# The decay angle of a gated linear attention by VectorE's reciprocal of the signed real part, with orders written out further and constants loaded first

## What was changed

im/re is formed with a reciprocal on VectorE of the signed real part plus a tiny number (safe_re, inv_re, t). The half turn for a negative real part is made by one operation (half) from the sign and a row of alternating 0.5 and -0.5. The names r, s, sgn and h2 on VectorE and abs_re and ln_re on ScalarE go. The written-out orders reach to the end of unit 3 in place of unit 1, with the start times of units 5 and 6 set anew, and the load of the three constants stands first in FIRST_SP in place of behind the first weights and q, k.

```diff
@@ -52,9 +52,8 @@
 W_SLOTS, W2_SLOTS = 6, 3
 W_ORDER = [0, 1, 8, 2, 9, 3, 10, 4, 11, 5, 12, 6, 13, 7, 14, 15]
 
-DVE_OPS = ["r", "t", "s", "sq", "sgn", "h1", "h2", "mc", "pscan", "wrap1", "wrap2", "pcarry", "lscan", "clamp", "lcarry",
-           "least", "bad", "qd", "kd", "qc", "qs", "kc", "ks"]
-ACT_OPS = ["abs_re", "ln_re", "inv_re", "sq_re", "sq_im", "atan", "ln_w", "inv_mag", "ln_eps", "exp_up", "exp_down", "abs_turn", "cos", "sin"]
+DVE_OPS = ["half", "inv_re", "t", "sq", "h1", "mc", "pscan", "wrap1", "wrap2", "pcarry", "lscan", "clamp", "lcarry", "least", "bad", "qd", "kd", "qc", "qs", "kc", "ks"]
+ACT_OPS = ["safe_re", "sq_re", "sq_im", "atan", "ln_w", "inv_mag", "ln_eps", "exp_up", "exp_down", "abs_turn", "cos", "sin"]
 
 
 def pass_of(c):
@@ -91,17 +90,17 @@
 SLOTS = HD // SLOT
 
 
-PREP_DVE = {"r": -0.33, "t": 0.33, "s": 1.0, "sq": 2.0, "sgn": 2.67, "h1": 3.33, "h2": 4.0, "mc": 4.0, "pscan": 4.67, "wrap1": 5.67,
+PREP_DVE = {"half": -0.33, "inv_re": 0.0, "t": 0.67, "sq": 2.0, "h1": 3.33, "mc": 4.0, "pscan": 4.67, "wrap1": 5.67,
             "wrap2": 6.33, "pcarry": 6.34, "lscan": 7.0, "clamp": 8.0, "lcarry": 8.01, "least": 8.02, "bad": 8.03, "flag": 9.0,
             "qd": 9.01, "kd": 9.67, "qc": 11.33, "qs": 12.0, "kc": 12.33, "ks": 13.0}
-PREP_ACT = {"abs_re": -2.0, "ln_re": -1.5, "inv_re": -1.0, "sq_re": 0.5, "sq_im": 1.0, "atan": 2.0, "ln_w": 3.0, "inv_mag": 4.5,
+PREP_ACT = {"safe_re": -1.0, "sq_re": 0.5, "sq_im": 1.0, "atan": 2.0, "ln_w": 3.0, "inv_mag": 4.5,
             "ln_eps": 5.0, "exp_up": 8.5, "exp_down": 9.0, "abs_turn": 10.0, "cos": 10.5, "sin": 10.51}
 
-FIRST_UNITS = 2
+FIRST_UNITS = 4
 FIRST_STEPS = FIRST_UNITS * FT
 
-PREP_START = {3: (18.5, 0.55), 4: (34.5, 0.65), 5: (48.0, 1.0), 6: (62.5, 0.9)}
-CHUNK_START = {3: (35.5, 3.0), 4: (49.5, 3.8), 5: (65.0, 3.8), 6: (81.5, 3.8)}
+PREP_START = {5: (38.5, 0.75), 6: (65.0, 1.05)}
+CHUNK_START = {5: (71.0, 2.0), 6: (83.5, 3.1)}
 ITEMS = {("S", 0): 0.0, ("S", 1): 0.14, ("T", 0): 0.27, ("T", 1): 0.41, ("Y", 0): 0.59, ("G", 0): 0.77}
 
 
@@ -143,54 +142,77 @@
 FIRST_DVE = """
-sq.0 mc.0 r.0 t.0 s.0 lscan.0 sq.1 clamp.0 sgn.0 h1.0 lcarry.0 least.0 bad.0 h2.0 qd.0 pscan.0 mc.1 wrap1.0 kd.0 wrap2.0 sq.2 r.1
...
+sq.0 mc.0 lscan.0 sq.1 half.0 clamp.0 inv_re.0 mc.1 half.1 t.0 half.2 inv_re.1 inv_re.2 t.1 lcarry.0 least.0 bad.0 h1.0 t.2
...
 FIRST_ACT = """
-sq_re.0 abs_re.0 sq_im.0 ln_re.0 ln_w.0 inv_re.0 sq_re.1 inv_mag.0 ln_eps.0 sq_im.1 TRIG atan.0 EXP exp_up.0 abs_re.1 exp_down.0
...
+sq_re.0 sq_im.0 ln_w.0 sq_re.1 inv_mag.0 ln_eps.0 safe_re.0 sq_im.1 safe_re.1 sq_re.2 ln_w.1 sq_im.2 exp_up.0 safe_re.2 TRIG
...
 FIRST_SP = """
-W qk.0 W const v.0 v.1 v.2 W W W qc.0 qs.0 a.1 qc.1 general.0 qs.1 W qc.2 v.3 W qs.2 general.1 W qk.1 v.4 W general.2 W a.2 v.5 W
...
+const qk.0 W W v.0 v.1 v.2 W a.1 qc.0 qs.0 W qc.1 qs.1 general.0 qc.2 v.3 W W qs.2 general.1 W qk.1 v.4 W a.2 general.2 W v.5 W W
...
@@ -411,7 +433,7 @@
             def load_a(u):
                 for n in passes_of(u - 1):
                     dma.wait_ge(act_prep[n], max(act_n("sq_re", n), act_n("sq_im", n)))
-                    dma.wait_ge(prep[n], dve_n("sgn", n))
+                    dma.wait_ge(prep[n], dve_n("t", n))
                 dma.dma_start(row(re), aT_re[:, u:u + 1, :]).then_inc(a_loaded, 16)
                 dma.dma_start(row(im), aT_im[:, u:u + 1, :]).then_inc(a_loaded, 16)
@@ -676,37 +698,33 @@
                 w, x, y, z, a_r, a_i = (tile[:, :, t0:t0 + t] for tile in (*roles(u), re, im))
                 done = lambda name: act.wait_ge(prep[n], dve_n(name, n))
                 acted = lambda name: act.wait_ge(act_prep[n], act_n(name, n))
-                if what == "abs_re":
+                if what == "safe_re":
                     if u == 0:
                         act.wait_ge(act_in[n], 32)
                     else:
                         act.wait_ge(a_loaded, 32 * (u + 1))
                         for before in passes_of(u - 1):
-                            act.wait_ge(prep[before], max(dve_n(part, before) for part in ("qc", "kc")))
-                    last = A(z, a_r, ACT.Abs)
-                elif what == "ln_re":
-                    acted("abs_re")
-                    for before in passes_of(u - 1) if u > 0 else ():
-                        act.wait_ge(prep[before], max(dve_n(part, before) for part in ("qs", "ks")))
-                    last = A(x, z, ACT.Ln, bias=tiny[:, 0:1])
-                elif what == "inv_re":
-                    acted("ln_re")
-                    last = A(x, x, ACT.Exp, scale=-1.0)
+                            act.wait_ge(prep[before], max(dve_n(part, before) for part in ("qs", "ks")))
+                    last = A(x, a_r, ACT.Identity, bias=tiny[:, 0:1])
                 elif what == "sq_re":
                     if u == 0:
                         act.wait_ge(act_in[n], 32)
                     if u > 0:
+                        act.wait_ge(a_loaded, 32 * (u + 1))
                         for before in passes_of(u - 1):
                             act.wait_ge(turned["qc"][before], 48)
                     last = A(w, a_r, ACT.Square)
                 elif what == "sq_im":
+                    if u == 0:
+                        act.wait_ge(act_in[n], 32)
                     if u > 0:
+                        act.wait_ge(a_loaded, 32 * (u + 1))
                         for before in passes_of(u - 1):
                             act.wait_ge(turned["kc"][before], 48)
                     last = A(y, a_i, ACT.Square)
                 elif what == "atan":
-                    done("s")
-                    last = A(x, z, ACT.Arctan, scale=-1.0)
+                    done("t")
+                    last = A(x, x, ACT.Arctan)
                 elif what == "ln_w":
                     done("sq")
                     last = A(w, w, ACT.Ln)
@@ -857,36 +875,31 @@
                 STT, TT, TS = V.scalar_tensor_tensor, V.tensor_tensor, V.tensor_scalar
                 done = lambda name: dve.wait_ge(prep[n], dve_n(name, n))
                 acted = lambda name: dve.wait_ge(act_prep[n], act_n(name, n))
-                if what == "r":
-                    acted("inv_re")
-                    last = TT(z, z, x, ALU.mult)
+                if what == "half":
+                    acted("safe_re")
+                    if u == 0:
+                        dve.wait_ge(const_loaded, 48)
+                    last = STT(z, x, 0.0, c_sides[:, :].unsqueeze(1).broadcast_to([P, KT, TU])[:, :, t0:t0 + t], ALU.is_lt, ALU.mult)
+                elif what == "inv_re":
+                    acted("safe_re")
+                    done("half")
+                    last = V.reciprocal(x, x)
                 elif what == "t":
-                    acted("inv_re")
-                    last = TT(x, a_i, x, ALU.mult)
-                elif what == "s":
-                    done("r")
-                    done("t")
-                    last = STT(z, z, 2.0, x, ALU.subtract, ALU.mult)
+                    done("inv_re")
+                    last = STT(x, x, 1.0 / TINY, a_i, ALU.min, ALU.mult)
                 elif what == "sq":
                     acted("sq_re")
                     acted("sq_im")
                     last = STT(w, w, TINY, y, ALU.max, ALU.add)
-                elif what == "sgn":
+                elif what == "h1":
                     acted("atan")
-                    last = TS(z, a_r, 0.0, -1.0 / np.pi, ALU.is_lt, ALU.mult)
-                elif what == "h1":
-                    done("sgn")
-                    last = STT(x, z, 0.5 / np.pi, x, ALU.add, ALU.mult)
-                elif what == "h2":
-                    done("h1")
-                    if u == 0:
-                        dve.wait_ge(const_loaded, 48)
-                    last = STT(z, z, -np.pi / 2, c_sides[:, :].unsqueeze(1).broadcast_to([P, KT, TU])[:, :, t0:t0 + t], ALU.mult, ALU.mult)
+                    last = TS(x, x, 0.5 / np.pi, None, ALU.mult)
                 elif what == "mc":
                     acted("ln_w")
                     last = TS(y, w, 0.5, LOG_MAX_MAG, ALU.mult, ALU.min)
                 elif what == "pscan":
-                    done("h2")
+                    done("half")
+                    done("h1")
                     if not begins:
                         dve.wait_ge(prep[n - 1], dve_n("pcarry", n - 1))
                     for kk in range(KT):
@@ -1229,7 +1242,7 @@
                "w2_in": _first_weights(moe2_w_in), "w2_out": _second_weights(moe2_w_out)}
     steps = np.arange(P)
     arrays["upto"] = (steps[:, None] <= steps[None, :]).astype(np.float32)
-    arrays["sides"] = np.tile(np.array([1.0, -1.0], np.float32), (P, TU // 2))
+    arrays["sides"] = np.tile(np.array([0.5, -0.5], np.float32), (P, TU // 2))
     arrays["ident"] = np.eye(P, dtype=np.float32)
     args = {n: nc.dram_tensor(n + "_dram", a.shape, F32, kind="ExternalInput").ap() for n, a in arrays.items()}
     out = nc.dram_tensor("out_dram", [P, KT, TOK], F32, kind="ExternalOutput").ap()
```

(83 more changed lines are left out.)

## The program it belongs to

```python
mag = np.sqrt(a_re * a_re + a_im * a_im)
scale = np.minimum(mag, 0.999) / (mag + 1e-06)
a_re_n, a_im_n = (a_re * scale, a_im * scale)
for t in range(S):
    ar, ai = (a_re_n[:, :, t, :, None], a_im_n[:, :, t, :, None])
    new_re = ar * S_re - ai * S_im
    new_im = ar * S_im + ai * S_re
    kv = np.einsum('bhd,bhe->bhde', k[:, :, t], v[:, :, t])
    S_re, S_im = (new_re + kv, new_im)
    y[:, :, t] = np.einsum('bhd,bhde->bhe', q[:, :, t], S_re)
...
h = x @ w_in                                         # first layer
g = np.maximum(h, 0.0) + np.log1p(np.exp(-np.abs(h)))
x = g @ w_out
h = x @ w_in                                         # second layer, other weights
g = np.where(h > 0.0, h, alpha * (np.exp(np.minimum(h, 0.0)) - 1.0))
return g @ w_out
```

## Baseline

| | before |
|---|---|
| time, median of 3 (lowest to highest) | 1009.23 us (1008.48 to 1009.39) |
| profiled execution: its time, its span | 1006.76 us, 1005.0 us |
| TensorE matmul busy | 948.9 us (94%) |
| VectorE busy | 636.4 us (63%), 1084 instructions |
| ScalarE busy | 560.8 us (56%), 897 instructions |
| transfers | 71.69 MB, mean 71 GB/s |

### Its profile

One profiled execution on the slowest core, in us unless ns is written; L12 is line 12 of the kernel. 1 busy time (PEld: TensorE's weight loads), 2 busy tenths in 40 slices (PEclk: granted clock), 3 DMA queues, 4 the chain that ended last, 5 costly groups with the idle time before them and its releaser, 6 DMA issues.

```text
span 1005.0 us, 16322 instructions
## 1 busy us (share of the span) xinstructions
PE 948.9 (94%) x6340; PEld 862.1 (86%) x6340; DVE 636.4 (63%) x1084; ACT 560.8 (56%) x897; POOL 38.1 (4%) x76
## 2 busy tenths in 40 slices
PE   0779999998999989999999999999999999999998
PEld 0669899998899989999999998888888888888886
DVE  6899989749868778687644675444445444444443
ACT  7889688647675677685634774224333243332322
POOL 0301010100000000100100000000000000000000
PEclk9799999998999999999999999999999999999999
DMA  6858455344092370550800541001010010010000
GB/s 218 175 165 150 144 80 117 58 95 138 21 157 66 59 174 20 68 119 11 113 18 1 168 139 56 1 1 63 1 64 0 1 64 1 29 35 1 32 0 33
DMA packets 35683, 71.69 MB, mean 71 GB/s; under 512 B 4208, under 2 KB 20720, under 8 KB 35568
## 3 DMA queue, kind: packets, MB, share of 16 engines
q1 hardware_dynamic: 32304, 60.90, 24.0%
q0 software_dynamic: 3264, 9.44, 6.7%
HBM read 42.01 MB, written 9.44 MB: 51 GB/s over the span
## 4 chain that ended last, share of the span: by engine, by line
PE 76%; DVE 9%; issue 4%; ACT 4%; DMA 4%; SPq 1%; POOL 0%; ACTq 0%; DVEq 0%; POOLq 0%
PE acc L1149 12%; PE hps L1129 11%; PE acc L1151 11%; PE acc L1150 11%; PE hps L1130 11%; PE hps L1131 11%; PE aps L1109 3%; PE aps L1080 3%; DMA qT<-t_a 2%; PE aps L1102 2%; DMA kT<-t_c 1%; ACT L671 1%; PE aps L1084 1%; DVE t_b L894 1%; DMA sides<-sides_dram 1%
## 5 line engine op out<-in xcount | busy, mean ns | idle before, releaser
L777 ACT ACTIVATE sp<-hps 128x512 f32<-128x512 f32 x96 | 57.5, 599 | 224.6 <-PE hps L1131 224.6
L1000 DVE TENSOR_SCALAR gh<-sp 128x512 fp32r<-128x512 f32 x96 | 41.0, 427 | 203.0 <-PE acc L1151 203.0
L989 DVE SCALAR_TENSOR_TENSOR sp<-hps,sp 128x384 f32<-128x384 f32 (+1 forms) x224 | 135.9, 608 | 40.5 <-ACT sp L770 31.3
L1149 PE MATMUL acc<-gh,wb_h 128*128 128x384 f32 x384 | 134.0, 349 | 4.1 <-ACT y_sb L787 2.7
L1151 PE MATMUL acc<-gh,wb_l 128*128 128x384 f32 x384 | 129.3, 337 | 0.0
L1150 PE MATMUL acc<-gl,wb_h 128*128 128x384 f32 x384 | 129.2, 336 | 0.0
L1149 PE MATMUL acc<-gh,wa_h 128*128 128x512 f32 x288 | 112.0, 389 | 0.0
L1150 PE MATMUL acc<-gl,wa_h 128*128 128x512 f32 x288 | 112.0, 389 | 0.0
L1151 PE MATMUL acc<-gh,wa_l 128*128 128x512 f32 x288 | 112.0, 389 | 0.0
L764 ACT ACTIVATE sp<-hps 128x384 f32<-128x384 f32 x128 | 62.4, 488 | 61.4 <-PE hps L1131 57.8
L998 DVE CAST gh<-sp 128x384 fp32r<-128x384 f32 x128 | 45.4, 355 | 70.9 <-PE acc L1151 70.1
(11 more groups left out here) (133 smaller groups left out, 2007.7 us busy)
## 6 DMA issues: line engine op xcount, KB each, us to landing
stage<-w_in_dram SPq DMA_DIRECT2D x16, 384.0 KB, 4.0
stage<-w_out_dram SPq DMA_DIRECT2D x16, 384.0 KB, 4.0
vs<-v_in_dram SPq DMA_DIRECT2D x24, 224.0 KB, 2.6
qq<-qT_in_dram SPq DMA_DIRECT2D x8, 576.0 KB, 4.2
...
```

Source lines behind the costliest of these rows:

```text
L989: V.scalar_tensor_tensor(whole, hps[g % 3][:, 0:width(u)], 0.0, whole, ALU.max, ALU.add).then_inc(g_sum, 1)
L1149: MM(ps, w_h[:, f, d, :], gh[:, g % 2, 0:n], start=f == 0, stop=False)
```

## Expected

VectorE's in-order queue was taken to bound the kernel where the change acts, TensorE being busy from 100 us on. Savings of 3.5 + 2.6 + 2.5 + 1 = 9.6 us gave 999 us, 8 in 10 between 988 and 1028.

## Timing with the edit

The kernel now needs 3.7% more time.

| | before | changed |
|---|---|---|
| time, median (lowest to highest) | 1009.31 us (1008.48 to 1014.32, 4 runs) | 1047.34 us (1044.98 to 1048.26, 4 runs) |
| ratio to before, 95% interval | | 1.037 (1.0347 to 1.0393) |
| span of the profiled execution | 1005.0 us | 1044.9 us |
| VectorE busy | 636.4 us | 661.6 us |
| ScalarE busy | 560.8 us | 542.2 us |

What follows compares the result with a forecast made beforehand.

Steps and rivals of the forecast that it cites:

- the reciprocal, which no row prices; at the price of any other one-input form, 0.42 to 0.55 us: VectorE's short passes at 128x384: with the reciprocal at that price, the operations sum to 2.0 us instead of 3.2 us.
- The case that the prediction set against its forecast: Iterative reciprocal on VectorE, 3.3 us short, 10 us full width; later units stall 2 us each; about 1025 us; slower 0.33.
- The saving that was forecast for a cheap price: Whole kernel: 3.5 us short passes, 2.6 constants, 2.5 full-width pass, 1 its successor; 9.6 us in sum.
- rewritten orders may add or lose a few: Rewritten instruction orders: allowed a few us either way beside the 9.6 us sum, with no size of their own.
- The term of 2.6 us for the constants: Early VectorE wait for sides: goes because constants are sent ahead of q, k and weights, saving 2.6 us.
- before it is wanted: Start of the kernel: q comes about 1 us later behind the constants, but still before it is needed.

## Afterwards

### Why the prediction was wrong

The kernel became 38 us slower (1009.3 to 1047.3 us, ratio 1.037), where 999 us had been forecast. The main cause is the price of VectorE's reciprocal: 2.52 us at 128x384 and 7.35 us at 128x1152. With a multiplication in its place, all else as changed, the kernel takes 995.9 us, 51.5 us less, for 51.2 us less VectorE time.

- **The step that failed: "the reciprocal, which no row prices; at the price of any other one-input form, 0.42 to 0.55 us".** It is 2.52 us, and a multiplication by a constant there 0.41 us. With its price put in, the operations that the change touches in a short pass on VectorE go not from 3.2 to 2.0 us but from 3.2 to 4.0 us. In a full pass they go from 7.5 us (five operations of 1.35 us and one of 0.75 us) to 10.8 us (the reciprocal of 7.35 us and three others of 3.45 us).

- **The case that the prediction set against its forecast, a dear reciprocal at about 1025 us, had the mechanism and its sizes wrong twice.** It took the reciprocal at eight times a simple form, 3.3 and 10 us; measured are six times the multiplication at the short width (2.52 against 0.41 us) and 5.4 times the tensor-tensor form at full width (7.35 against 1.35 us). And it let each later unit lose some 2 us. With reciprocals in the first four passes alone and multiplications in the six later ones the kernel took 1007.5 us, 39.9 us less than with all ten, so each of the six costs about 6.6 us. By its own terms (a loss of 7 us up to the first full pass and six units at 2 us) this case comes to 1028 us, where the range ended. What was wrong is the cost of a later pass: VectorE was busy 45 of 50 us from 100 us on in the kernel before, and that slack was taken for a cushion. The sum that TensorE needs for the next step stands behind the reciprocal in the same queue, so a slack that is spread over 50 us does not help with a block of 7.35 us. TensorE stood still for 3.5 to 6.8 us behind each of the six (30.7 us together). When it began again, the granted clock was 0.50 in five of them; in the one behind the pause of 3.5 us it fell to that level 1.3 us later. For the reciprocal at 166 us it is 4.6 us of standing still and 2.7 us of slow matmuls. Over the whole kernel TensorE's matmuls are busy 963.3 us with the reciprocal and 948.3 us with the multiplication, 15.0 us of the 50.3 us between the spans.

  The Trainium skill, "VectorE: DVE Perf Modes", section "Walkthrough: the 8-slice pipeline in each mode", gives the reciprocal iterative divide operations with a repeat count of 8. The trace agrees that it is no operation of one step per element, but its slope, (7350 - 2524) ns / 768 = 6.3 ns an element, is 6.0 times that of a tensor-tensor operation, (1349 - 549) / 768 = 1.04 ns, and 14 times that of the multiplication by a constant (0.45 ns); here the measurement decides.

- **The saving that was forecast for a cheap price was 9.6 us; measured are about 6 and 14 us.** In the old orders with the constants first and a multiplication for the reciprocal the kernel takes 1003.8 us beside 1010.1 us before (ratio 0.9942, 0.9918 to 0.9966); in the new orders 995.9 us (ratio 0.9848, 0.981 to 0.9885). So the direction of this step was right and the forecast of 999 us lies between the two. The arithmetic was worth less than summed, and "rewritten orders may add or lose a few" was 8 us of gain with a cheap operation, and 15.6 us of loss with the reciprocal.

- **The term of 2.6 us for the constants did not come.** With this part of the change alone the ratio is 0.9995 (0.9977 to 1.0013). The wait for the constants was real, but q and k land next: VectorE waits 1.2 us for k in its place. The prediction had said that q comes later "before it is wanted"; for k that was wrong. What is left, 1.2 us at the end of the first unit, shrinks to half a microsecond behind the fourth.

- **Why the new orders pay all of the 51 us and the old ones 28 us** is shown in the traces, but not tested by itself. Up to the end of unit 1 the reciprocal costs the same in both, 23.8 and 23.3 us; behind it 26.5 us in the new orders and 7.5 us in the old ones. In the old orders three of the six later reciprocals of full width fall on waits that TensorE has anyway (5.3, 2.5 and 2.0 us with the reciprocal, 3.5, 2.4 and 1.7 us with the multiplication), in the new ones none does. Cutting each reciprocal in three and spreading the pieces changed 1047.3 to 1044.0 us, with overlapping intervals, so the length of the block is not the main part of it. No run moved a reciprocal of full width to another place in the new orders.
